# Attention scores from products over 48 rows, and a second bonus sum in fp32

**Profiler page.** The page is one execution under the profiler, slowest core; times in us unless marked ns, Lnnn a source line. Parts: engine busy times, 40 slices in busy tenths (PEclk is TensorE's granted clock), DMA queues, the critical chain, the costliest instruction groups (busy, mean ns, idle before and its releaser), DMA issues.

```text
span 979.7 us, 15779 instructions
## 1 busy us (share of the span) xinstructions
PE 875.7 (89%) x4691; PEld 745.5 (76%) x4692; DVE 452.2 (46%) x791; ACT 297.7 (30%) x589; POOL 445.5 (45%) x336
## 2 busy tenths in 40 slices
PE   4988889562998999999989689999999999999997
PEld 4777778442898897888979568888888888888885
DVE  6999999740443444434343245532323323233221
ACT  4556555100121222122212133432332323323322
POOL 9677667165374634336270124334344343343332
PEclk9999999776899999999999879999999999999999
DMA  5777666046423323220700100010010000100000
GB/s 150 220 216 212 196 207 196 26 125 193 150 89 104 121 88 122 95 96 16 281 16 16 41 17 25 9 41 25 1 49 16 33 24 8 39 19 7 33 1 32
DMA packets 46262, 82.09 MB, mean 84 GB/s; under 512 B 6416, under 2 KB 21648, under 8 KB 45840
## 3 DMA queue, kind: packets, MB, share of 16 engines
q1 hardware_dynamic: 37632, 64.51, 20.1%
q0 software_dynamic: 3584, 11.01, 4.2%
q10 hardware_dynamic: 5008, 6.11, 1.7%
HBM read 66.08 MB, written 15.53 MB: 83 GB/s over the span
## 4 chain that ended last, share of the span: by engine, by line
PE 65%; issue 18%; DVE 11%; POOL 3%; ACT 1%; DMA 1%; DVEq 0%; POOLq 0%; ACTq 0%; PEldq 0%
PE bank L1221 9%; PE bank L1223 8%; PE bank L1222 8%; PE bank L1310 5%; PE bank L1311 5%; PE bank L1312 5%; PE bank L1324 5%; PE bank L1326 5%; PE bank L1325 5%; DVE xcur L814 3%; DVE am L663 2%; PE bank L1246 2%; PE bank L1162 2%; PE bank L1121 2%; POOL glo L589 2%
## 5 line engine op out<-in xcount | busy, mean ns | idle before, releaser
L589 POOL TENSOR_TENSOR glo<-gf,ghi 128x512 fp32r<-128x512 f32 x96 | 124.1, 1292 | 242.6 <-ACT ghi L1066 242.6
L1081 ACT ACTIVATE he<-bank 128x512 f32<-128x512 f32 x96 | 57.4, 598 | 265.1 <-PE bank L1312 265.1
L1310 PE MATMUL bank<-x2hi,win_hi 128*128 128x512 f32 x288 | 115.1, 400 | 1.8 <-DVE x2lo L888 1.8
L899 DVE TENSOR_SCALAR he<-he 128x512 f32<-128x512 f32 x96 | 40.9, 426 | 162.5 <-ACT he L1081 162.5
L1324 PE MATMUL bank<-ghi,wout_hi 128*128 128x512 f32 x288 | 112.3, 390 | 1.2 <-POOL glo L589 1.2
L1311 PE MATMUL bank<-x2lo,win_hi 128*128 128x512 f32 x288 | 113.2, 393 | 0.0
L1312 PE MATMUL bank<-x2hi,win_lo 128*128 128x512 f32 x288 | 113.2, 393 | 0.0
L1326 PE MATMUL bank<-ghi,wout_lo 128*128 128x512 f32 x288 | 112.2, 390 | 0.0
L1325 PE MATMUL bank<-glo,wout_hi 128*128 128x512 f32 x288 | 112.1, 389 | 0.0
L1221 PE MATMUL bank<-w_sb,hThi 128*128 x248 | 89.4, 360 | 13.6 <-issue 11.8
L1223 PE MATMUL bank<-w_sb,hTlo 128*128 x248 | 86.4, 348 | 2.5 <-issue 2.5
(11 more groups left out here) (182 smaller groups left out, 1697.6 us busy)
## 6 DMA issues: line engine op xcount, KB each, us to landing
w_raw_up<-w SPq DMA_DIRECT2D x12, 768.0 KB
w_raw_down<-w SPq DMA_DIRECT2D x12, 768.0 KB, 6.2
w_raw<-w SPq DMA_DIRECT2D x24, 256.0 KB, 3.3
y_rows<-ye ACTq DMA_DIRECT2D x31, 192.0 KB, 1.9
k_in<-kT SPq DMA_DIRECT2D x48, 96.0 KB, 2.3
r_in<-rT SPq DMA_DIRECT2D x48, 96.0 KB, 2.5
kn_in<-kn SPq DMA_DIRECT2D x24, 192.0 KB, 2.8
vT_in<-vT SPq DMA_DIRECT2D x48, 96.0 KB, 2.8
```

Of the source, the lines that this page charges most:

```text
L589: pool.tensor_tensor(glo[f % GS][:, :], gf[f % 2][:, :], ghi[f % GS][:, :].bitcast(F32), ALU.subtract).then_inc(s.g_lo, 1)
L1081: act.activation(he[f % 2][:, :], bank[3 + f % 2][:, :], ACT.Exp).then_inc(s.exp_done, 1)
L1310: pe.matmul(bank[3 + f % 2][:, :], win_hi[:, k, cols], x2hi[par][:, k, :], start=(k == 0), stop=False)
```

**Old kernel.**

- median of 3 runs: 949.97 us (948.88 to 950.91)
- span of the profiled execution: 979.7 us
- PE busy: 875.7 us, 89% of the span
- DVE busy: 452.2 us, 46%
- POOL busy: 445.5 us, 45%
- ACT busy: 297.7 us, 30%

**Reference program.**

```
def _attn_ref(r, k, v, w, u):                # B, H, S, D = 4, 8, 768, 48
    state = zeros((B, H, D, D))
    for t in range(S):
        kt, vt, rt = k[:, :, t], v[:, :, t], r[:, :, t]
        cur = einsum('bhd,bhe->bhde', u[None] * kt, vt)
        y[:, :, t] = einsum('bhd,bhde->bhe', rt, state + cur)
        state = w[None, :, :, None] * state + einsum('bhd,bhe->bhde', kt, vt)
    return y
```

**Modification.**

- `heads` takes r_s and k_s directly, 48 rows at a time: eight products a chunk of 48 rows by 128 columns, from partitions 0 and 64, in place of four of 128 rows by 256 columns. The two halves of a pair write different PSUM banks. r_blk, its ACT copies and the two memsets that cleared it are gone.
- u is folded into `spread_u`, four matrices of 128 by 128 made once. `own_sum` becomes four fp32 products of 128 columns with rk = r * k. times_u, rk_highs and rk_lows are gone.
- `age` moves from POOL to ACT, four instructions a chunk in place of one.
- ACT's rows_out now handles chunk n-1 in pass n, after `expert_highs(n)`.
- The routing tables get another place in SBUF.

```
             def products(n, use, slot, fresh):
...
                 if not fresh:
-                    pool.wait_ge(s.rk_low, n - 1)
+                    pool.wait_ge(s.own_psum, n - 1)
...
-                pool.tensor_tensor(rk[slot][:, :, :], ru[slot][:, :, :], k_in[slot][:, :, :], ALU.mult)
+                pool.tensor_tensor(rk[slot][:, :, :], r_in[slot][:, :, :], k_in[slot][:, :, :], ALU.mult)
...
             def mask(n, slot, fresh):
...
-                    dve.copy_predicated(am[slot][:, 2 * i:2 * i + 2, :, :] ...
+                    dve.copy_predicated(am[slot][:, :, i, :], maskf ... .to_broadcast([P, G, C]), ps_s[i])
...
-            def rk_lows(n, slot, fresh):
...
-                dve.tensor_tensor(rklo[slot], rk[slot], rkhi[slot].bitcast(F32), ALU.subtract)
...
+            def age(b, c):
+                n = NC * b + c
+                if c or not isinstance(b, int) or b:
+                    act.wait_ge(s.state_done, 2 * n)
                 for g in range(G):
-                    act.activation(ru[slot][:, g, :], r_in[slot][:, g, :], ACT.Copy, scale=u_in[:, g:g + 1])
+                    last = act.activation(aged[:, g, :, :], state[c % 2][:, g, :, 0:DH], ACT.Copy, scale=decay[:, g:g + 1])
...
+                    if c < NC - 1:
+                        age(b, c)
                     expert_highs(b, c)
...
+                    if not (fresh and c == 0):
+                        rows_out(n - 1, ...)
...
             def heads(n, slot, use, fresh):
                 pe.wait_ge(s.scaled, 2 * n + 2)
-                pe.wait_ge(s.r_blk_done, 2 * n + 2)
...
                 for g in range(G):
-                    last = pe.matmul(ps_s[g // 2][:, g % 2, :, :] ..., k_s[slot][:, g, :], r_blk[slot][:, g, :, :] ...)
+                    for half in range(2):
+                        rows = slice(64 * half, 64 * half + DH)
+                        last = pe.matmul(ps_s[half][:, g, :], k_s[slot][rows, g, :], r_s[slot][rows, g, :], start=True, stop=True)
...
             def own_sum(n, slot, fresh):
...
-                pe.wait_ge(s.rk_low, n + 1)
-                pe.matmul(out, spread[:, :], rkhi[slot] ..., start=True, stop=False)
-                pe.matmul(out, spread[:, :], rklo[slot] ..., start=False, stop=True)
+                pe.wait_ge(s.rk_done, n + 1)
+                for g in range(G):
+                    last = pe.matmul(ps_c[:, g, :], spread_u[:, g, :], rk[slot][:, g, :], start=True, stop=True)
```

More of the change, by code:

```diff
@@ L221, in view @@
             return bank[b][:, lo:lo + n]
-        ps_s = [view(i, 512).rearrange("p (g a t) -> p g a t", g=2, a=2) for i in range(2)]
+        ps_s = [view(i, 512).rearrange("p (g t) -> p g t", g=G) for i in range(2)]
         ps_y = [view(2 + i, 512).rearrange("p (g t) -> p g t", g=G) for i in range(2)]
@@ L457, in _ @@
             for i in range(2):
-                pool.memset(r_blk[i][:, :, :, :], 0.0).then_inc(s.blocks_ok, 1)
-            for i in range(2):
                 pool.memset(kn_s[i][:, :, :], 0.0)
@@ L479, in products @@
                 if not fresh:
-                    pool.wait_ge(s.rk_low, n - 1)
+                    pool.wait_ge(s.own_psum, n - 1)
                     pool.sem_inc(s.pool_turn, 1)
-                pool.wait_ge(s.ru_done, G * n + G)
-                pool.sem_inc(s.pool_turn, 1)
                 pool.wait_ge(s.rk_in[slot], 64 * use + 64)
[L485 to L493, removed]
+                pool.tensor_tensor(rk[slot][:, :, :], r_in[slot][:, :, :], k_in[slot][:, :, :], ALU.mult).then_inc(s.rk_done, 1)
             def split(hi, lo, raw, n, done, amount):
@@ L662, in mask @@
                 for i in range(2):
[L663 to L674 removed]
+                    dve.copy_predicated(am[slot][:, :, i, :], maskf[:, :].bitcast(I32).unsqueeze(1).to_broadcast([P, G, C]),
+                                        ps_s[i]).then_inc(s.masked, 1)
             def own_term(n, use, slot):
@@ L924, in _ @@
         def _(act):
[L925 to L948, removed]
+            def age(b, c):
+                n = NC * b + c
+                if c or not isinstance(b, int) or b:
+                    act.wait_ge(s.state_done, 2 * n)
                 for g in range(G):
-                    act.activation(ru[slot][:, g, :], r_in[slot][:, g, :], ACT.Copy, scale=u_in[:, g:g + 1]).then_inc(s.ru_done, 1)
+                    last = act.activation(aged[:, g, :, :], state[c % 2][:, g, :, 0:DH], ACT.Copy, scale=decay[:, g:g + 1])
+                last.then_inc(s.aged_ok, 1)
             def expert_highs(b, c):
@@ L971, in _, with batch @@
             act.activation(warm[:, :], ident[:, 0:1], ACT.Copy)
-            act.wait_ge(s.blocks_ok, 2)
-            def batch(b, fresh, last):
+            act.wait_ge(s.pads_ok, 3)
+            act.wait_ge(s.tables_ready, 1)
+            def batch(b, fresh):
                 for c in range(NC):
                     n = NC * b + c
+                    if c < NC - 1:
+                        age(b, c)
                     expert_highs(b, c)
[L978 to L986, removed]
+                    if not (fresh and c == 0):
+                        rows_out(n - 1, (NC // 2) * b + (c + 1) // 2 - 1, (c + 1) % 2, fresh and c < 3)
             act.wait_ge(s.spread_ok, 2)
-            act.activation(spread[:, :], halves[:, :], ACT.Copy).then_inc(s.spread_ok, 1)
             act.wait_ge(s.const_dma, 64)
[L990 to L997, removed]
+            for g in range(G):
+                act.activation(spread_u[:, g, :], halves[:, :], ACT.Copy, scale=u_in[:, g:g + 1]).then_inc(s.spread_ok, 1)
+            batch(0, True)
+            with act.Fori(1, B) as b:
+                batch(b, False)
+            rows_out(NT - 1, NT // 2 - 1, (NT - 1) % 2, False)
             act.wait_ge(s.route, 2)
@@ L1127, in own_sum @@
                 if fresh:
-                    pe.wait_ge(s.spread_ok, 3)
+                    pe.wait_ge(s.spread_ok, 2 + G)
                 else:
                     pe.wait_ge(s.own_done, n)
-                pe.wait_ge(s.rk_low, n + 1)
-                out = ps_c.rearrange("p g t -> p (g t)")
-                pe.matmul(out, spread[:, :], rkhi[slot][:, :, :].rearrange("p g t -> p (g t)"), start=True, stop=False)
-                pe.matmul(out, spread[:, :], rklo[slot][:, :, :].rearrange("p g t -> p (g t)"), start=False, stop=True).then_inc(s.own_psum, 1)
+                pe.wait_ge(s.rk_done, n + 1)
+                for g in range(G):
+                    last = pe.matmul(ps_c[:, g, :], spread_u[:, g, :], rk[slot][:, g, :], start=True, stop=True)
+                last.then_inc(s.own_psum, 1)
             def old(b, c, slot, use, fresh):
```

20 lines of the change are left out of this document (4 added, 16 removed).

**Predicted.** DVE with its lock waits, in one ring with PE, was the bound. Period 6.92 to 5.80 over 23 chunks saves 25.8 us, plus 2.1 at the start: 27.9, scaled to 27.1 off 949.97, giving 922.9; range 915 to 939.

**After the run.** The edit saved 2.9% of the run time.

The changed kernel took 922.36 us (median of 4 runs, 918.83 to 923.94) against 950.44 (4 runs) before; the ratio is 0.9712, with a 95% interval from 0.9682 to 0.9742. The forecast was 922.9.

The account below looks back on a forecast made before the run.

Parts of the forecast that it names:

- The factor 0.97: Whole kernel: 950/979.7, scaling the 27.9 us saved in the profiled execution to 27.1 off the median.
- the prediction's last sign: Stretches after the attention keep their lengths; a change over 2 us means the sum used the wrong stretch.
- The halves: New heads on PE: two row halves work at the same time, 16 records in 1.01 us, against 1.83 before.
- Rival B: Heads on PE: row halves don't load at the same time, period 6.32 to 6.45, 936 to 939 us; chance 0.25.
- the lock waits: DVE's r_s and k_s wait out POOL steps on shared ports: 1.19 us a chunk, kept, bounds nought and 2.0.
- DVE's ring: DVE's steps of one attention chunk, lock waits included: 5.76 us after the change, against PE's 5.49.
- rk_lows and own_sum's wait: Attention chunk: rk_lows leaves DVE, period 6.92 to 6.18; own_sum follows rows_logits at once, period 5.76.
- The start: First chunk: heads 0.9 us sooner and 1.5 shorter, own_sum gives back 0.3; first xT at 19.4, 2.1 us saved.
- Loads: SP's DMA issues in the attention: the same bytes need 237 GB/s at period 5.8; effect nought.
- Rival C: DVE's r_s and k_s both wait out a full POOL step: period 6.6, 941 us; chance 0.07.
- Rival D: Heads on PE: array empties between row halves, 0.280 us a record, period 9.0, 997 us; chance 0.05.
- Rival E: Attention: own_sum or aged comes later than assumed and DVE idles for what it saved, 949 to 951 us; chance 0.03.

Follow-up runs that it names:

- e0_before: The kernel before, unchanged, profiled a second time: 948.77 us, profiled span 946.7.
- e4_one_half: The changed kernel with all eight products of heads on rows 0 to 47, leaving out the second head's scores: 944.14 us, ratio 0.9938.
- e3_age_pool: The changed kernel with the ageing back on POOL as one instruction at the head of its chunk: 925.72 us, ratio 0.9732.
- e2_own_only: The kernel before with the new own_sum alone, keeping old heads with r_blk and ageing on POOL: 935.82 us, ratio 0.9831.
- e7_pool_later: The changed kernel with two idle clears put on POOL where the r_blk clears stood: 923.58 us in one run.
- e8_store_act: The changed kernel with the store of x issued by ACT behind its own rows_out, not by SP: 926.34 us, ratio 0.9724.

**Why the prediction was right, and where its steps were not.**

**The time.** Forecast 922.9, measured 922.36; the period 5.80 against 5.76. Up to the last xT the forecast had 25.8 + 2.1 = 27.9 us. Measured it is 25.1 against e0_before, 25.0 of it from the period and 0.1 from the start; against the first profile, which the forecast was made on, it is 26.8. The medians differ by 28.1, so that the time came out within 0.6 us is in part luck: the spans behind the last xT differ by 1.6, and the rest is spread of the runs. The factor 0.97 had no ground, since the 29.7 us that it spreads over the kernel lie behind the attention; without it the forecast is 922.1. By the prediction's last sign (stretches behind the attention that change by more than 2 us) the first profile, with 799.1 us against 766.2, would have spoken against it; e0_before, with 767.8, does not.

**The halves.** Forecast: 16 records in about 1.01 us and 0.1 for the switch. Measured 1.09, and another 0.1 in L1090 behind them. Taken from inside, a group of another shape, it was the term with the most money in it, and e4_one_half shows what it was worth: 22 us. Rival B was undersized: serial halves take 1.98 us, not 1.84, and such a kernel runs at 944, not at 936 to 939.

**The bound.** Here the step failed. The forecast kept the lock waits at 1.19 and let DVE's ring (5.76) lead PE (5.49). In fact the waits fell to 0.32 and PE took the lead at 5.63. e3_age_pool names the cause: moving the ageing off POOL, priced there at nought with bounds on both sides, takes 0.78 of 0.87 us of waiting away. PE's sum was mis-sized by 0.14: own_sum takes 1.00 and not 0.92, and so it does in e2_own_only with the old heads, so this goes with inside behind it and not with the new heads. L1090 takes 0.87 and not 0.77 behind the new heads, 0.86 behind those of e4_one_half on one half, and 0.77 behind the whole-array heads of e2_own_only. That the two errors left the period within 0.04 is luck; the lower bound of the range (no lock waits, PE decides) was the true case, with a PE sum 0.14 too small.

**The lock.** The working says that the extra time is a number of whole POOL steps. Its own rows show less: r_s and k_s wait for the end of the step under way, so k_s is longer by 1.06 us where rk takes 1.71, and r_s by 0.33 where kn_s takes 1.00.

**rk_lows and own_sum's wait.** Right: own_sum follows rows_logits at once, and DVE has lost 0.66 us a chunk. e2_own_only gave 935.82 where the sum (PE 6.3) gave 936 to 938.

**The start.** Forecast 2.1 us, measured 0.1 in one profile and 0.9 in the other. Two terms failed. The forecast said the r_blk clears hide behind the earlier heads; without them POOL's kn_s comes sooner and meets k_s(0), which then takes 1.49 us for 0.69 and also starts 0.33 later, so that heads begins at 13.58 and not near 12.3. The first group itself came out as forecast, 2.01 us. But only that group was taken as slow, while L1090, L1097 and own_sum are slow too (1.60, 1.76 and 1.33 us), and the 1.5 us won on heads go there. e7_pool_later shows that late clears don't hide either: PE then waits 0.45 us for kn_s.

**Loads.** Forecast nought at 237 GB/s. 243 were reached, but SP, which issues ten DMAs in 5.15 us, is close to the period, and behind the short last chunk of a batch it falls behind: v_in is late by about 1 us, in two chunks of 24:

```profile
85.86 1.02 PE L1090 MATMUL bank<-v_in,kn_s 128*112 128x96 f32 x8 [1.22 <-DMA v_in<-vn]
...
92.66 1.02 PE L1090 MATMUL bank<-v_in,kn_s 128*112 128x96 f32 x8 [0.97 <-DMA v_in<-vn]
```

Two chunks of 7.05 and 6.79 us in place of 5.76 make 2.3 us. With one issue less on SP (e8_store_act) both are gone.

**Rival C** (more lock) is what e8_store_act shows in small: 0.17 us a chunk. **Rival D** is refuted by the 1.09 us of heads, 0.07 a record where it needed 0.15 or more. **Rival E** is refuted by the time and by own_sum, which follows rows_logits at once.

**What to carry to other kernels.**

Count the work of each engine per period before and after an edit, and expect nothing from relief of an engine that is second: here two edits are worth 2 and 15 us alone and 24 together. A lock between two engines is a matter of who stands where at the time, so a step moved off the other engine's queue can take away nearly its whole length in waits (0.78 us here for a step of 0.83), and the waits can come back with an edit elsewhere. When two faults alternate (late loads in some periods, a lock wait in the others), a cure of one may not show in the time, so read the period and the waits before calling it useless.

**What the runs showed that was not expected.**

- Products on two row halves of the array: 16 fp32 records of 48 rows by 128 columns in 1.09 us, and 1.98 on one half.
- Going from the whole array to a split one or back costs about 0.1 us at each change: own_sum 1.00 before inside against 0.92 for the same eight records elsewhere, L1090 0.87 behind heads against 0.77.
- The first products of the attention run at about half pace for 5 to 7 us from their start at 12.5 to 13.6, at a granted clock of 1.00 in the rows.
- The layers behind the attention vary by more than most edits here are worth: 765.3 to 778.6 us from the last xT to the end over the profiled executions, with the same code there, and 799 in the first profile of before.
